# Softmax columns of an attention stage moved into PSUM, and its pooled normalisation moved to GpSimd

## The chip, the cores and the metric

The kernel runs on one core of a Trainium2 chip. The metric is the device time of one execution in microseconds (us), lower is better; a kernel's time is the median of its runs. PE is TensorE, ACT is ScalarE, DVE is VectorE, POOL is GpSimd and SP is SyncE, which issues the transfers.

## What is computed

Attention over 4 batches of 8 heads, 576 tokens of 64 numbers, in two parts: a local one in which each token sees its nearest neighbours, and one over tokens pooled by four. Two gated feed-forward layers follow, on 2304 tokens of 512 numbers with a hidden width of 1536.

```python
def sm_attn(qq, kk, vv):
    s = scale * np.matmul(qq, kk.transpose(0, 1, 3, 2))
    s = s - np.max(s, axis=-1, keepdims=True)
    a = np.exp(s)
    a = a / (np.sum(a, axis=-1, keepdims=True) + 1e-09)
    return np.matmul(a, vv)
out_d = sm_attn(q_d, k_d, v_d)             # means over 4 tokens each
out_up = np.repeat(out_d, factor, axis=2)
...
scores = np.where(mask, scores, -1000000000.0)      # mask: abs(i - j) < 4, then the same softmax
out_local = np.matmul(attn, v)
attn_out = out_up + out_local
...
gate = 1.0 / (1.0 + np.exp(-(x @ w_gate)))         # layer 1
x = gate * (x @ w_val) @ w_out
g = x @ w_gate2                                    # layer 2
y = g * (1.0 / (1.0 + np.exp(-g))) * (x @ w_val2) @ w_out2
```

## The kernel before, in words

**The attention stage** works in 16 units; a unit is one batch with two heads. For each head the local scores form five blocks of 116 queries by 122 keys, four "full" ones in PSUM banks 0 and 1 and a last one in banks 2 and 3, beside the pooled scores (two halves of 72 by 144). That makes 14 rows of softmax statistics per unit: ten local, four pooled (`LG` = 10, `ROWS` = 14). The engines' programs are written out by hand, each in its own order, and meet through semaphores:

- PE, `unit`: `scores_full` of unit u + 1, `weigh_full` and `turn_rest` of unit u - 1, `scores_rest` of u + 1, `turn_full` of u (transposes of the normalised blocks, head by head, each after its `normed`), `gather_v` of u (pooled V), `weigh_rest` of u - 1.
- ACT, `unit`: `take_full` (copies the transposed blocks out of PSUM), `exps_rest`, `take_rest` (L593 is its first copy), `exps_full` of u + 1 (L561). After some units, `split_b`: the rounded high part of one of the seven matrices made from the layer's input.
- DVE, `unit`: `top_full` (maxima, L713) and `negate` (bias product, L732) for u + 1; then for u `add_eps` (L738), `invert` (L743), three `norm_local` chunks of 4, 4 and 2 blocks (L748) and `norm_pooled` (L753); `top_rest` (L720, L722) and `negate` for u + 1; `copy_pooled` and `combine` of u - 1 (the sum of the two parts, L776); `take_v`. Maxima `top`, `total_eps` and `inv` are SBUF tiles, two copies each.
- POOL: `pool_qk(u + 2)` (L421, L423, L425: sums of four tokens of Q and K, wanted by `scores_rest`), and between units the low parts for the feed-forward layers: `split_a`, `split_s`, `split_b` (L476), `sum_t` (L492). In units 0, 1, 2, 7, 8 and 10 to 14 this work stands ahead of `pool_qk` and first waits in `normalized(u)` until DVE has done all four normalisations of unit u.
- SP: loads of Q, K and V four units ahead, stores of the finished units, and two half loads of the first feed-forward input.

**The feed-forward layers** run in 72 steps, each a seven-product (Strassen) form of a 2x2 block product, every product as three matmuls of high and low parts. For new weights POOL forms sums and low parts (`sum_s`, `split_a`, `split_s`, L457, `split_o`) before the products.

The lines that matter most to the change:

```python
nc.vector.tensor_tensor(bias[:, par, cols], top[:, par, cols], neg_scale[:, cols], ALU.mult)
nc.vector.tensor_tensor(p, p, inv[:, par, a:b].unsqueeze(2).to_broadcast([QB, b - a, KB]), ALU.mult)
pool.wait_ge(normed, 4 * (u + 1))
```

Of the kernel before, what the change touches and what calls it, by code (L numbers as in the profile page):

```python
# [15 lines left out]
POOLED = 4  # L16
# [34 lines left out]
SCORE_BANK = ((0, 1), (2, 3))  # L51
TURN_BANK = (4, 5, 4, 5)
# [6 lines left out]
EPS = 1e-9  # L59
NEG = -2.0 ** 33  # L60
# [48 lines left out]
def build(nc, qk_t, v_win, v_rows, constants, gathers, w_in, w_out, out):  # L109
    with ExitStack() as ctx:  # L110
# [29 lines left out]
        with ExitStack() as att:  # L140
# [12 lines left out]
            top = ab("top", [QB, 2, ROWS])  # L153
            bias = ab("bias", [QB, 2, ROWS])
            total = ab("total", [QB, 2, ROWS])
            total_eps = ab("total_eps", [QB, 2, ROWS])
            inv = ab("inv", [QB, 2, ROWS])
            neg_scale = ab("neg_scale", [QB, ROWS])
            repeats = ab("repeats", [QB, ROWS])
# [32 lines left out]
        normed = sem("normed")  # L192
        turned = sem("turned")
# [58 lines left out]
        def pooled_scores(head):  # L252
            return ps[0:QT, SCORE_BANK[1][head], POOL_COL:POOL_COL + 2 * SD]

# [158 lines left out]
        def _(pool):  # L413
# [81 lines left out]
            def normalized(u):  # L495

                pool.wait_ge(normed, 4 * (u + 1))
# [3 lines left out]
            for u in range(UNITS):  # L501
                if u == 0:
                    normalized(u)
                    split_a(0)
                if u == 1:
                    normalized(u)
                    split_s(0, 3, 5)
                if u == 2:
                    normalized(u)
                    split_s(0, 5, MATS)  # L510
                if u == 7:
                    normalized(u)
                    split_b(0, 0)
                if u == 8:
                    normalized(u)
                    split_b(0, 1)
                if u == 10:
                    normalized(u)
                    sum_t(0, 0)
                if u == 11:  # L520
                    normalized(u)
                    sum_t(0, 1)
                    split_b(0, 2)
                if u == 12:
                    normalized(u)
                    sum_t(0, 2)
                    split_b(0, 3)
                if u == 13:
                    normalized(u)
                    sum_t(0, 3)  # L530
                    split_b(0, 4)
                if u == 14:
                    normalized(u)
                    split_b(0, 5)
                if u + 2 < UNITS:
                    pool_qk((u + 2) // AHEAD, (u + 2) % AHEAD)
            normalized(UNITS - 1)
            split_b(0, 6)
# [169 lines left out]
        def _(dve):  # L708
            def top_full(u, par):
# [3 lines left out]
                nc.vector.tensor_reduce(top[:, par, 0:LA].rearrange("p (a g) -> p a g", g=FULL), s,  # L713
                                        AX.X, ALU.max).then_inc(maxed, 1)

            def top_rest(u, par):
# [3 lines left out]
                nc.vector.tensor_reduce(top[:, par, LA:LG], ps[0:QB, banks, LAST_COL:LAST_COL + KB], AX.X, ALU.max)  # L720
                s = ps[0:QT, banks, POOL_COL:POOL_COL + 2 * SD].rearrange("p a (g k) -> p a g k", k=SD)
                nc.vector.tensor_reduce(top[0:QT, par, LG:ROWS].rearrange("p (a g) -> p a g", g=2), s,  # L722
# [5 lines left out]
            def negate(u, rest, par):  # L728
# [3 lines left out]
                nc.vector.tensor_tensor(bias[:, par, cols], top[:, par, cols], neg_scale[:, cols],  # L732
# [522 lines left out]
```

## Time and profile before

| | |
|---|---|
| median of 3 runs | 970.88 us (969.59 to 972.11) |
| profiled execution, its own time | 972.81 us |
| its span, first to last instruction | 971.0 us, mean granted PE clock 0.995 |
| PE busy | 954.4 us (98%) |
| DVE busy | 740.5 us (76%) |
| ACT busy | 340.1 us (35%) |
| POOL busy | 310.4 us (32%) |

Busy shares are means over two stages with different limits: the attention stage takes the first 140 us or so, the feed-forward layers the rest. Matmuls are pipelined, so a busy PE is not PE at its peak. The granted clock is given as a share of the full 2.4 GHz. In a timeline row the numbers are the start and the length in us, "x3" means three instructions merged into a row, and the bracket at its end is the engine's idle time before it with the instruction that ended it.

### The profile page before, as it was taken

Reading aid. Unit: us, or ns where it says so; the run is one execution under the profiler, and the core shown is the slowest. Engines: PE = TensorE matmul, PEld = TensorE weight load, DVE = VectorE, ACT = ScalarE, POOL = GpSimd, SP = SyncE. Lnnn points to the kernel's source line nnn. Section 1 sums busy time; section 2 is a strip of 40 time slices with the busy share of each in tenths; the row PEclk is TensorE's granted clock in tenths of the full one; section 3 lists DMA queues with packets and bytes.
Section 4 is the critical chain, followed back from the end, with each engine's and each line's share of the span. In section 5 each row is a group of like instructions: output and inputs, shape, how many; then the busy total and the mean of one; then the engine's idle time right before and its main releaser. Section 6 shows DMA issues by size and latency. Waiting matters only on the chain.

```text
span 971.0 us, 16780 instructions
## 1 busy us (share of the span) xinstructions
PE 954.4 (98%) x6206; PEld 918.7 (95%) x6206; DVE 740.5 (76%) x1257; ACT 340.1 (35%) x861; POOL 310.4 (32%) x280
## 2 busy tenths in 40 slices
PE   8999899999999999999999999999999999999998
PEld 5777678999999999999999999999999999999998
DVE  5899967877767677667677788788787887777776
ACT  6798964444212122121122344442221222111111
POOL 4525758998500300003001678885003000000000
PEclk9899999999999999999999999999999999999999
DMA  7466449876796555776555787766965555765552
GB/s 280 155 235 224 159 157 358 329 299 262 300 358 230 195 205 219 283 262 234 196 195 195 263 324 281 291 261 244 347 233 195 203 207 218 269 232 205 195 195 87
DMA packets 44522, 232.60 MB, mean 240 GB/s; under 512 B 4768, under 2 KB 6048, under 8 KB 35232
## 3 DMA queue, kind: packets, MB, share of 16 engines
q1 hardware_dynamic: 44448, 231.63, 64.0%
q8 instruction: 44, 0.72, 0.3%
q14 instruction: 30, 0.25, 0.1%
HBM read 160.83 MB, written 70.78 MB: 239 GB/s over the span
## 4 chain that ended last, share of the span: by engine, by line
PE 88%; POOL 3%; DVE 3%; DMA 2%; issue 2%; ACT 1%; SPq 0%; POOLq 0%; DVEq 0%
PE ps L1106 17%; PE ps L1107 17%; PE ps L1108 17%; PE ps L1115 10%; PE ps L1117 10%; PE ps L1116 10%; PE ps L936 1%; DMA a_kept<-a_mat 1%; PE ps L973 1%; PE ps L930 1%; DMA x_raw<-activations 1%; DVE p_loc L748 1%; POOL x_raw L492 1%; PE ps L1003 1%; PE ps L1036 1%
## 5 line engine op out<-in xcount | busy, mean ns | idle before, releaser
L1106 PE MATMUL ps<-b_mat,a_mat 128*128 128x384 f32 x1008 | 337.7, 335 | 2.4 <-POOL a_mat L457 1.9
L1107 PE MATMUL ps<-b_mat,a_mat 128*128 128x384 f32 x1008 | 336.8, 334 | 0.0
L1108 PE MATMUL ps<-b_mat,a_mat 128*128 128x384 f32 x1008 | 336.8, 334 | 0.0
L694 ACT ACTIVATE ps<-gate 128x768 f32<-128x768 f32 x72 | 58.8, 816 | 400.4 <-DVE gate L875 400.3
L1106 PEld LDWEIGHTS ps<-b_mat,a_mat 128*128 128x128 f32 x1008 | 189.2, 188 | 4.7 <-POOL a_mat L457 2.8
L1115 PE MATMUL ps<-h_mat,o_mat 128*128 128x384 f32 x576 | 192.9, 335 | 0.3 <-DVE h_mat L817 0.2
L1117 PE MATMUL ps<-h_mat,o_mat 128*128 128x384 f32 x576 | 192.4, 334 | 0.0
L1116 PE MATMUL ps<-h_mat,o_mat 128*128 128x384 f32 x576 | 192.4, 334 | 0.0
L1107 PEld LDWEIGHTS ps<-b_mat,a_mat 128*128 128x128 f32 x1008 | 189.2, 188 | 0.0
L1108 PEld LDWEIGHTS ps<-b_mat,a_mat 128*128 128x128 f32 x1008 | 189.2, 188 | 0.0
L833 DVE TENSOR_TENSOR y_sum<-ps,y_sum 128x384 f32<-128x384 f32 x240 | 132.8, 554 | 65.1 <-PE ps L1117 65.1
L492 POOL TENSOR_TENSOR x_raw<-x_raw 128x384 f32<-128x384 f32 x48 | 50.6, 1077 | 247.8 <-DVE b_mat L807 233.5
L701 ACT ACTIVATE h_mat<-ps 128x768 fp32r<-128x768 f32 x72 | 58.6, 814 | 189.1 <-DVE ps L886 189.1
L1115 PEld LDWEIGHTS ps<-h_mat,o_mat 128*128 128x128 f32 x576 | 108.1, 188 | 1.5 <-DVE h_mat L817 1.4
L1116 PEld LDWEIGHTS ps<-h_mat,o_mat 128*128 128x128 f32 x576 | 108.1, 188 | 0.0
L1117 PEld LDWEIGHTS ps<-h_mat,o_mat 128*128 128x128 f32 x576 | 108.1, 188 | 0.0
L817 DVE TENSOR_TENSOR h_mat<-ps,h_mat 128x768 fp32r<-128x768 f32 x72 | 69.0, 958 | 31.4 <-ACT h_mat L701 31.4
L886 DVE TENSOR_TENSOR ps<-ps,value 128x768 f32<-128x768 f32 x72 | 69.6, 966 | 2.5
L875 DVE TENSOR_TENSOR gate<-ps,u 128x384 f32<-128x384 f32 x72 | 40.1, 558 | 33.3 <-PE ps L1108 33.2
L863 DVE TENSOR_TENSOR value<-ps,u 128x384 f32<-128x384 f32 x72 | 40.1, 558 | 32.0 <-PE ps L1108 31.8
L457 POOL TENSOR_TENSOR a_mat<-s_raw,a_mat 128x1024 fp32r<-128x1024 f32 (+1 forms) x25 | 57.8, 2312 | 5.4 <-DVE p_pool L753 5.4
L431 POOL TENSOR_TENSOR a_mat<-a_raw,a_mat 128x768 fp32r<-128x768 f32 x24 | 44.5, 1856 | 43.4 <-ACT a_mat L608 37.6
(91 smaller groups left out, 1156.1 us busy)
## 6 DMA issues: line engine op xcount, KB each, us to landing
a_mat<-a_kept SPq DMA_DIRECT2D x48, 1792.0 KB, 7.2
a_kept<-a_mat SPq DMA_DIRECT2D x24, 1792.0 KB, 7.6
o_mat<-o_kept SPq DMA_DIRECT2D x48, 512.0 KB, 7.5
a_raw<-in_w_in SPq DMA_DIRECT2D x24, 512.0 KB, 3.8
o_kept<-o_mat SPq DMA_DIRECT2D x24, 512.0 KB, 3.8
qk_in<-in_qk_t SPq DMA_DIRECT2D x16, 576.0 KB, 5.5
x_raw<-activations SPq DMA_DIRECT2D x5, 1536.0 KB, 11.6
o_raw<-in_w_out SPq DMA_DIRECT2D x24, 256.0 KB, 2.9
```

The costliest lines, as they stand in the source:

```text
L492: last = nc.gpsimd.tensor_tensor(dst[:, c], a[:, c], b[:, c], ALU.subtract)
L694: nc.scalar.activation(both, gate[:], ACT.Sigmoid).then_inc(sig_done, 1)
L701: nc.scalar.activation(h_mat[:, F % RING, 0].rearrange("p (a t) -> p a t", a=2), both, ACT.Copy).then_inc(h_hi_done, 1)
L817: nc.vector.tensor_tensor(lo, both, hi.bitcast(F32), ALU.subtract).then_inc(h_lo_done, 1)
L833: nc.vector.tensor_tensor(dst, src, dst, ALU.add).then_inc(y_added, 1)
L886: nc.vector.tensor_tensor(both, both, value[:], ALU.mult).then_inc(prod_done, 1)
L1106: nc.tensor.matmul(dst, w[:, 0, :], x[:, 0, :], start=(c == 0), stop=False)
L1107: nc.tensor.matmul(dst, w[:, 0, :], x[:, 1, :], start=False, stop=False)
L1108: last = nc.tensor.matmul(dst, w[:, 1, :], x[:, 0, :], start=False, stop=(c == 1))
L1115: nc.tensor.matmul(dst, w[:, 0, :], x[:, 0, :], start=start, stop=False)
L1116: nc.tensor.matmul(dst, w[:, 0, :], x[:, 1, :], start=False, stop=False)
L1117: return nc.tensor.matmul(dst, w[:, 1, :], x[:, 0, :], start=False, stop=stop)
```

## The change

- `top`, `total_eps` and `inv` are no longer SBUF tiles. The maxima of the full blocks lie in columns 488 and up of PSUM bank 0, those of the rest in bank 2, eps sums and local inverses in bank 6 behind the 464 columns of the local output. There is one copy of each, so `add_eps(u)` also waits for `weigh_full` of unit u - 1, which writes that bank.
- `invert` is two instructions: ten local inverses into PSUM, four pooled ones into the SBUF tile `inv_pool`.
- `norm_local` runs as two chunks, four blocks and six blocks. `normed` counts 2 a unit.
- `norm_pooled` is a GpSimd instruction; PE's `turn_rest` waits for its semaphore `pool_normed`.
- GpSimd's slot u is `norm_pooled(u)`, `pool_qk(u + 2)`, then the split work; the waits in `normalized` are gone. `split_s(0)` is one instruction, not two.
- The factor 4 for pooled sums (`repeats`) is gone; the host's gather constants carry 1/4.
- PE waits for DVE's memsets before the first scores.

```diff
@@ -49,6 +49,7 @@
...
 SCORE_BANK = ((0, 1), (2, 3))
+TOP_COL = FULL * KB
 TURN_BANK = (4, 5, 4, 5)
@@ -57,6 +58,8 @@
...
 EPS = 1e-9
+EPS_COL = SPLIT
+INV_COL = SPLIT + ROWS
 NEG = -2.0 ** 33
@@ -150,13 +153,10 @@
...
             pt_pool = ab("pt_pool", [QT, GG, 2, QT])
-            top = ab("top", [QB, 2, ROWS])
             bias = ab("bias", [QB, 2, ROWS])
             total = ab("total", [QB, 2, ROWS])
-            total_eps = ab("total_eps", [QB, 2, ROWS])
-            inv = ab("inv", [QB, 2, ROWS])
+            inv_pool = ab("inv_pool", [QT, 2, GG])
             neg_scale = ab("neg_scale", [QB, ROWS])
-            repeats = ab("repeats", [QB, ROWS])
             pooled_out = ab("pooled_out", [P, SD])
@@ -252,6 +254,11 @@
...
 
+        top_local = ps[0:QB, SCORE_BANK[0][0], TOP_COL:TOP_COL + LA]
+        top_last = ps[0:QB, SCORE_BANK[1][0], TOP_COL:TOP_COL + ROWS - LA]
+        total_eps = ps[0:QB, OUT_BANK[0], EPS_COL:EPS_COL + ROWS]
+        inv = ps[0:QB, OUT_BANK[0], INV_COL:INV_COL + ROWS]
+
         block = ctx.enter_context(nc.Block())
@@ -492,50 +499,42 @@
...
 
-            def normalized(u):
-
-                pool.wait_ge(normed, 4 * (u + 1))
+            def norm_pooled(u):
+
+                p = p_pool[:, u % 2]
+                pool.wait_ge(pool_inverted, u + 1)
+                nc.gpsimd.tensor_tensor(p, p, inv_pool[:, u % 2].unsqueeze(2).to_broadcast([QT, GG, SD]),
+                                        ALU.mult).then_inc(pool_normed, 1)
 
...
             for u in range(UNITS):
+                norm_pooled(u)
+                if u + 2 < UNITS:
+                    pool_qk((u + 2) // AHEAD, (u + 2) % AHEAD)
                 if u == 0:
-                    normalized(u)
                     split_a(0)
                 if u == 1:
-                    normalized(u)
-                    split_s(0, 3, 5)
-                if u == 2:
-                    normalized(u)
-                    split_s(0, 5, MATS)
+                    split_s(0)
                 if u == 7:
-                    normalized(u)
                     split_b(0, 0)
                 if u == 8:
-                    normalized(u)
                     split_b(0, 1)
                 if u == 10:
-                    normalized(u)
                     sum_t(0, 0)
                 if u == 11:
-                    normalized(u)
                     sum_t(0, 1)
...
                 if u == 12:
-                    normalized(u)
                     sum_t(0, 2)
...
                 if u == 13:
-                    normalized(u)
                     sum_t(0, 3)
...
                 if u == 14:
-                    normalized(u)
                     split_b(0, 5)
-                if u + 2 < UNITS:
-                    pool_qk((u + 2) // AHEAD, (u + 2) % AHEAD)
-            normalized(UNITS - 1)
-            split_b(0, 6)
+                if u == 15:
+                    split_b(0, 6)
             sum_s(1)
@@ -710,16 +709,16 @@
...
                 s = ps[0:QB, SCORE_BANK[0][0]:SCORE_BANK[0][1] + 1, 0:FULL * KB].rearrange("p a (g k) -> p a g k", k=KB)
-                nc.vector.tensor_reduce(top[:, par, 0:LA].rearrange("p (a g) -> p a g", g=FULL), s,
+                nc.vector.tensor_reduce(top_local.rearrange("p (a g) -> p a g", g=FULL), s,
                                         AX.X, ALU.max).then_inc(maxed, 1)
...
                 banks = slice(SCORE_BANK[1][0], SCORE_BANK[1][1] + 1)
-                nc.vector.tensor_reduce(top[:, par, LA:LG], ps[0:QB, banks, LAST_COL:LAST_COL + KB], AX.X, ALU.max)
+                nc.vector.tensor_reduce(top_last[:, 0:2], ps[0:QB, banks, LAST_COL:LAST_COL + KB], AX.X, ALU.max)
                 s = ps[0:QT, banks, POOL_COL:POOL_COL + 2 * SD].rearrange("p a (g k) -> p a g k", k=SD)
-                nc.vector.tensor_reduce(top[0:QT, par, LG:ROWS].rearrange("p (a g) -> p a g", g=2), s,
+                nc.vector.tensor_reduce(top_last[0:QT, 2:].rearrange("p (a g) -> p a g", g=2), s,
                                         AX.X, ALU.max).then_inc(maxed, 1)
@@ -729,28 +728,25 @@
...
                 cols = columns(rest)
-                nc.vector.tensor_tensor(bias[:, par, cols], top[:, par, cols], neg_scale[:, cols],
+                nc.vector.tensor_tensor(bias[:, par, cols], top_last if rest else top_local, neg_scale[:, cols],
                                         ALU.mult).then_inc(biased, 1)
...
                 dve.wait_ge(expd, 2 * u + 2)
-                nc.vector.scalar_tensor_tensor(total_eps[:, par], total[:, par], EPS, repeats[:],
-                                               ALU.add, ALU.mult).then_inc(eps_added, 1)
+                if not isinstance(u, int) or u > 0:
+                    dve.wait_ge(weighed, 2 * u - 1)
+                nc.vector.tensor_scalar_add(total_eps, total[:, par], EPS).then_inc(eps_added, 1)
 
...
                 dve.wait_ge(eps_added, u + 1)
-                nc.vector.reciprocal(inv[:, par], total_eps[:, par]).then_inc(inverted, 1)
+                nc.vector.reciprocal(inv[:, 0:LG], total_eps[:, 0:LG]).then_inc(inverted, 1)
+                nc.vector.reciprocal(inv_pool[:, par], total_eps[0:QT, LG:]).then_inc(pool_inverted, 1)
 
...
                 p = p_loc[:, par, a:b, :]
-                nc.vector.tensor_tensor(p, p, inv[:, par, a:b].unsqueeze(2).to_broadcast([QB, b - a, KB]),
-                                        ALU.mult).then_inc(normed, 1)
-
-            def norm_pooled(u, par):
-                p = p_pool[:, par]
-                nc.vector.tensor_tensor(p, p, inv[0:QT, par, LG:].unsqueeze(2).to_broadcast([QT, GG, SD]),
+                nc.vector.tensor_tensor(p, p, inv[:, a:b].unsqueeze(2).to_broadcast([QB, b - a, KB]),
                                         ALU.mult).then_inc(normed, 1)
@@ -789,9 +785,7 @@
...
                 norm_local(u, 0, FULL, par)
-                norm_local(u, FULL, LA, par)
-                norm_local(u, LA, LG, par)
-                norm_pooled(u, par)
+                norm_local(u, FULL, LG, par)
                 if after:
@@ -887,12 +881,10 @@
...
             nc.vector.memset(zeros[:], 0.0).then_inc(warm_zero, 1)
-            nc.vector.memset(top[:], 0.0)
+            nc.vector.memset(top_last, 0.0)
             nc.vector.memset(total[:], 1.0)
             nc.vector.memset(neg_scale[:, 0:LG], -SCALE)
-            nc.vector.memset(neg_scale[:, LG:], -POOL_SCALE)
-            nc.vector.memset(repeats[:, 0:LG], 1.0)
-            nc.vector.memset(repeats[:, LG:], float(POOLED)).then_inc(rows_set, 1)
+            nc.vector.memset(neg_scale[:, LG:], -POOL_SCALE).then_inc(rows_set, 1)
             dve.wait_ge(rows_set, 1)
@@ -965,7 +957,7 @@
...
                 for head in range(2):
-                    pe.wait_ge(normed, 4 * u + head + 1)
+                    pe.wait_ge(normed, 2 * u + head + 1)
 
@@ -976,7 +968,7 @@
...
 
-                pe.wait_ge(normed, 4 * u + 4)
+                pe.wait_ge(pool_normed, u + 1)
                 pe.wait_ge(pt_ready, 4 * u + 1)
@@ -1056,6 +1048,7 @@
...
             pe.wait_ge(const_ready, 1)
+            pe.wait_ge(rows_set, 1)
             scores_full(0, 0)
@@ -1225,10 +1218,10 @@
...
     for token in range(P):
-        gather[token, token // POOLED] = 1.0
+        gather[token, token // POOLED] = 1.0 / POOLED
     for n in range(2):
         for m in range(REST * POOLED):
-            gather[SEQ // 2 * n + 2 * P + m - K0[REST_BLOCK[n]], QUADS + REST * n + m // POOLED] = 1.0
+            gather[SEQ // 2 * n + 2 * P + m - K0[REST_BLOCK[n]], QUADS + REST * n + m // POOLED] = 1.0 / POOLED
```

GpSimd, slot 11 of the attention stage, first as it was (x_raw is the feed-forward input, b_mat its split parts, qk_sum pooled Q and K):

```order
L492 TENSOR_TENSOR x_raw<-x_raw 128x384 [waits t_sum,normed]
L492 TENSOR_TENSOR x_raw<-x_raw 128x384
L476 TENSOR_TENSOR b_mat<-x_raw,b_mat 128x384 [waits b_hi]
L476 TENSOR_TENSOR b_mat<-x_raw,b_mat 128x384
L421 TENSOR_TENSOR qk_sum<-qk_in 128x288 [waits scored,qk_loaded1]
L423 TENSOR_TENSOR qk_sum<-qk_sum,qk_in 128x288 [waits qk_step]
L425 TENSOR_TENSOR qk_sum<-qk_sum,qk_in 128x288 [waits qk_step]
L492 TENSOR_TENSOR x_raw<-x_raw 128x384 [waits b_lo,t_sum,normed]
```

The same slot in the changed kernel:

```order
L506 TENSOR_TENSOR p_pool<-p_pool,inv_pool 72x576 [waits pool_inverted]
L428 TENSOR_TENSOR qk_sum<-qk_in 128x288 [waits scored,qk_loaded1]
L430 TENSOR_TENSOR qk_sum<-qk_sum,qk_in 128x288 [waits qk_step]
L432 TENSOR_TENSOR qk_sum<-qk_sum,qk_in 128x288 [waits qk_step]
L499 TENSOR_TENSOR x_raw<-x_raw 128x384 [waits t_sum]
L499 TENSOR_TENSOR x_raw<-x_raw 128x384
L483 TENSOR_TENSOR b_mat<-x_raw,b_mat 128x384 [waits b_hi]
L483 TENSOR_TENSOR b_mat<-x_raw,b_mat 128x384
L506 TENSOR_TENSOR p_pool<-p_pool,inv_pool 72x576 [waits pool_inverted]
```

The pooled sums now come directly behind the new normalisation and ahead of the subtractions, and no instruction of the split work waits for `normed`.

VectorE, first unit of the loop up to the maxima of the rest, as it was:

```order
L713 TENSOR_REDUCE top<-ps 116x8 [waits scored]
L732 TENSOR_TENSOR bias<-top,neg_scale 116x8 [waits maxed]
L738 SCALAR_TENSOR_TENSOR total_eps<-total,repeats 116x14 [waits expd]
L743 RECIPROCAL inv<-total_eps 116x14 [waits eps_added]
L748 TENSOR_TENSOR p_loc<-p_loc,inv 116x488 [waits inverted] x2
L748 TENSOR_TENSOR p_loc<-p_loc,inv 116x244 [waits inverted]
L753 TENSOR_TENSOR p_pool<-p_pool,inv 72x576
L720 TENSOR_REDUCE top<-ps 116x2 [waits scored]
L722 TENSOR_REDUCE top<-ps 72x4
```

And in the changed kernel, where every operand called ps lies in PSUM:

```order
L712 TENSOR_REDUCE ps<-ps 116x8 [waits scored]
L731 TENSOR_TENSOR bias<-ps,neg_scale 116x8 [waits maxed]
L738 REGISTER_ALU [waits expd]
L739 TENSOR_SCALAR ps<-total 116x14 [waits weighed]
L743 RECIPROCAL ps<-ps 116x10 [waits eps_added]
L744 RECIPROCAL inv_pool<-ps 72x4
L749 TENSOR_TENSOR p_loc<-p_loc,ps 116x488 [waits inverted]
L749 TENSOR_TENSOR p_loc<-p_loc,ps 116x732 [waits inverted]
L719 TENSOR_REDUCE ps<-ps 116x2 [waits scored]
L721 TENSOR_REDUCE ps<-ps 72x4
```

The pooled normalisation has left the queue, the inverse has become two, and of the three local chunks the last two are one.

## Rows read from the trace of the kernel before

**Rows 1.** Windows: start:end, length, busy us and count by engine, clock, DMA share, GB/s
```profile
23.04:48.78 25.74, 24.06 (x268) 18.38 (x269) 22.00 (x47) 20.36 (x102) 13.66 (x15) 0.87 0.44 150
...
176.12:971.00 794.88, 791.21 (x4558) 789.52 (x4557) 597.58 (x970) 204.69 (x297) 210.33 (x176) 1.00 0.65 243
```

**Rows 2.** Timeline of ACT, attention stage: start us, length, line, operation, idle before
```profile
37.25 0.37 ACT L593 ACTIVATE pt_loc<-ps 122x232 f32<-122x232 f32 x1 [0.22 <-PE ps L989]
...
48.78 0.37 ACT L593 ACTIVATE pt_loc<-ps 122x232 f32<-122x232 f32 x1 [3.79 <-PE ps L989]
...
55.69 0.37 ACT L593 ACTIVATE pt_loc<-ps 122x232 f32<-122x232 f32 x1 [0.22 <-PE ps L989]
...
69.86 0.42 ACT L593 ACTIVATE pt_loc<-ps 122x232 f32<-122x232 f32 x1
...
77.10 0.50 ACT L593 ACTIVATE pt_loc<-ps 122x232 f32<-122x232 f32 x1
...
84.42 0.37 ACT L593 ACTIVATE pt_loc<-ps 122x232 f32<-122x232 f32 x1 [0.48 <-PE ps L989]
...
93.31 0.36 ACT L593 ACTIVATE pt_loc<-ps 122x232 f32<-122x232 f32 x1 [0.57 <-PE ps L989]
...
107.80 0.50 ACT L593 ACTIVATE pt_loc<-ps 122x232 f32<-122x232 f32 x1
...
116.67 0.36 ACT L593 ACTIVATE pt_loc<-ps 122x232 f32<-122x232 f32 x1 [1.25 <-PE ps L989]
...
126.72 0.36 ACT L593 ACTIVATE pt_loc<-ps 122x232 f32<-122x232 f32 x1 [2.23 <-PE ps L989]
```

**Rows 3.** Timeline of the quiet unit at 56 us, VectorE, PE and PE's weight load
```profile
56.09 1.57 DVE L748 TENSOR_TENSOR p_loc<-p_loc,inv 116x488 f32<-116x488 f32 x3
...
57.05 1.01 PE L973 MATMUL ps<-consts,p_loc 116*122 116x116 f32 x8
...
59.43 0.28 PEld L930 LDWEIGHTS ps<-consts_r 116*116 116x116 f32 x2 [0.24 <-ACT p_loc L561]
...
63.38 0.66 PE L960 MATMUL ps<-qk_sum 64*72 64x144 f32 x8
```

**Rows 4.** Timeline of VectorE, then of GpSimd, 36 to 40 us
```profile
37.05 0.64 DVE L732 TENSOR_TENSOR bias<-top,neg_scale 116x8 f32<-116x8 f32 x1
...
38.08 2.78 DVE L748 TENSOR_TENSOR p_loc<-p_loc,inv 116x488 f32<-116x488 f32 x3
...
36.95 0.72 POOL L421 TENSOR_TENSOR qk_sum<-qk_in 128x288 f32<-128x288 f32 x1
37.74 0.95 POOL L423 TENSOR_TENSOR qk_sum<-qk_sum,qk_in 128x288 f32<-128x288 f32 x1
38.77 1.25 POOL L425 TENSOR_TENSOR qk_sum<-qk_sum,qk_in 128x288 f32<-128x288 f32 x1
```

**Rows 5.** Timeline of PE, two of its waits in the attention stage
```profile
40.60 0.93 PE L973 MATMUL ps<-consts,p_loc 116*122 116x116 f32 x4 [0.64 <-DVE p_loc L748]
...
119.00 1.04 PE L960 MATMUL ps<-qk_sum 64*72 64x144 f32 x8 [1.40 <-POOL qk_sum L425]
```

**Rows 6.** Groups of VectorE by form, 0 to 137 us: busy us, mean ns, idle before
```profile
L753 DVE TENSOR_TENSOR p_pool<-p_pool,inv 72x576 f32<-72x576 f32 x16 | 11.9, 746 | 0.0
...
L722 DVE TENSOR_REDUCE top<-ps 72x4 f32<-72x576 f32 x16 | 11.9, 743 | 0.0
...
L743 DVE RECIPROCAL inv<-total_eps 116x14 f32<-116x14 f32 x16 | 3.9, 241 | 0.6
```

**Rows 7.** Groups of GpSimd by form, 0 to 170 us: busy us, mean ns
```profile
L431 POOL TENSOR_TENSOR a_mat<-a_raw,a_mat 128x768 fp32r<-128x768 f32 x4 | 7.4, 1842 | 7.5 <-DVE p_pool L753 5.8 <-ACT a_mat L608 1.7
...
L457 POOL TENSOR_TENSOR a_mat<-s_raw,a_mat 128x512 fp32r<-128x512 f32 x2 | 2.5, 1272 | 5.4 <-DVE p_pool L753 5.4
```

**Rows 8.** Timeline of ACT at 20.9 us
```profile
20.92 0.36 ACT L571 ACTIVATE p_loc<-ps,bias 116x122 f32<-116x122 f32 x1 [0.79 <-DVE bias L732]
```

**Rows 9.** Timeline of GpSimd, a split of slot 11
```profile
103.56 1.98 POOL L492 TENSOR_TENSOR x_raw<-x_raw 128x384 f32<-128x384 f32 x2 [2.88 <-DVE p_pool L753]
```

More of the change, by code:

```diff
@@ L192, in build @@
         normed = sem("normed")
+        pool_inverted = sem("pool_inverted")
+        pool_normed = sem("pool_normed")
         turned = sem("turned")
```

## The prediction

> **What bounds the kernel now.** I first read busy time and granted clock by stretch. From 176.12 us to the end PE is busy 791.2 of 794.9 us at clock 1.00 [rows 1]: the two feed-forward layers are full of matmuls, and the change touches none of their instructions. Whatever it does must happen in the attention stage, whose stretch from 23.04 to 48.78 us shows a mean clock of only 0.87.
>
> Next I read the stage unit by unit. The beat is the start of ACT's copy of the last local blocks (`take_rest`, L593), once per unit [rows 2]. Where nothing interferes the beat is 6.91 us (48.78 to 55.69), and 7.24 us (69.86 to 77.10) where ACT also splits a part of B, in `unit` after u = 6, 7 and 10 to 14. Other beats are far longer: 11.53 us (37.25 to 48.78), 8.89 (84.42 to 93.31), 8.87 (107.80 to 116.67) and 10.05 (116.67 to 126.72).
>
> What holds the quiet beat? In the quiet unit [rows 3] PE waits 0.24 us for ACT's exponentials (L561) before the next scores, and in rows 2 ACT waits 0.22 us for PE's `turn_rest` (L989) before its copy. So the loop is ACT exponentials, PE scores, PE `weigh_full`, PE `turn_rest`, ACT copies, exponentials again. VectorE is not on it: a faster VectorE gains nothing in a quiet unit.
>
> What stretches the others? VectorE's normalisations and bias products stand still while GpSimd works [rows 4]. The bias product, eight columns, took 0.64 us and ended when GpSimd's L421 (36.95 + 0.72) ended; the three local chunks took 2.78 us instead of 1.57 [rows 3] while L423 and L425 ran. PE then waited 0.64 us for the second chunk [rows 5], and in this stretch the granted clock fell towards the lower of its levels (2.4 to 1.2 GHz), which is why one late unit cost 4.6 us and not one. The second costly place has another cause: PE waited 1.40 us at 119.00 for the pooled K and Q of GpSimd [rows 5], which does its splits ahead of the pooling and first waits for `normed`; a low clock followed there too.
>
> **The change, part by part.**
>
> *Operands into PSUM.* Maxima, sums and inverses leave SBUF, so bias product, inverse and local normalisation have one SBUF tensor at most. Both kinds of stretched row have two SBUF tensors. The reductions, which read PSUM alone, average 743 ns for 576 columns although GpSimd ran beside several of them, as fast as the pooled normalisation at its quiet 746 [rows 6]. I take it that the stretching goes. Worth, by beats [rows 2]: 11.53 - 6.92 = 4.61; 7.32 - 6.92 = 0.40 (77.10 to 84.42); 8.89 - 6.92 = 1.97; sum 6.98 us. Bounds: nothing, if the stretching has another cause, and these 6.98 us.
>
> *The fixed price of a PSUM operand.* Six instructions of a unit change their place. By rows 6 a PSUM source costs nothing extra (743 against 746 ns); I take 0, with the difference of the two rows (3 ns, either sign) as the bounds. The Trainium skill's page "VectorE: DVE Perf Modes", section "The TRN2 errata — SBUF-src ops pay a fixed extra latency per instruction", speaks against the change: it gives 120 cycles fixed for a PSUM source and 58 for an SBUF source, an estimated 65 ns more for each, 0.26 us on the four up to the second chunk; over nine plain units some 2 us, and the time would be 962.7. No such step shows in rows 6, so it gets no term.
>
> *Pooled normalisation to GpSimd.* VectorE loses an instruction of 746 ns, about 0.66 on its queue, and gains a second inverse, of four columns (0.1 to 0.24 us, 14 columns taking 241 ns [rows 6]). GpSimd gets 72x576. Between its own 512 columns at 1272 ns and 768 at 1842 ns [rows 7] that is 1.42 us; bounds 1.27 and 1.84. The reader is PE's `turn_rest` one unit later. Normalisation begins at 56.09 in the quiet unit [rows 3], the pooled inverse is there 0.2 later, GpSimd ends at 57.7; ACT's copy behind the next `turn_rest` starts one beat after 55.69, at 62.6 [rows 2], so PE needs it by about 62.2: 4.5 us of cover. Free while GpSimd is on time. VectorE's 0.5 us net counts once, at the start: ACT stood 0.79 us for the bias at 20.92 [rows 8], behind the chunks and the pooled part; gain 0.5 (bounds 0 and 0.79).
>
> *GpSimd's order.* A slot is now normalise (1.42), pool K and Q of unit u + 2 (0.72 + 0.95 + 0.94 with gaps, 2.7), then splits. Pooling ends at 56.3 + 1.42 + 2.7 = 60.4; PE wants it at 63.38 [rows 3]: 2.9 us of cover in a plain unit and about 3.2 in a long one. In slots 11, 12 and 13 `sum_t` and `split_b` follow, two 128x384 subtractions each, 1.98 us the pair [rows 9]: the slot needs 8.1 us and the beat gives 7.24. GpSimd is 0.9 us late after slot 11, 1.7 after 12, 2.6 after 13; the last pooling is in slot 13, 1.7 late, inside 3.2. So PE's wait at 119.00 goes, worth 8.87 - 7.24 = 1.63 and 10.05 - 7.24 = 2.81, together 4.44 us. Bounds: 0 if the slot stays too long, and 4.44. The transposes ahead of B's splits keep 2 to 4 us towards ACT by the same sum. As GpSimd is the tightest new queue I take off 0.5. SP's order is untouched, and the loads of K and Q that GpSimd awaits land before it comes to them, as it now arrives later.
>
> *Two chunks in place of three.* The second chunk grows from 488 to 732 columns, 0.25 us more, and the second inverse lies ahead: it ends 0.35 to 0.5 us later. PE starts `turn_full` at 57.05 and reaches its second head 0.47 later [rows 3], some 0.2 after the chunk is done now. PE will wait about 0.2 us there, mostly covered by the 0.24 it waits for ACT afterwards. I put 0.07 us on each of nine plain units, 0.6; bounds 0 and 0.25 each, 2.2.
>
> *Edits at nothing.* The new wait of the eps sum for `weigh_full`: PE does that right behind the scores that release VectorE's next maxima, 976 columns, which at the 743 ns for 576 of rows 6 are over 1.1 us; uncovered it would put some tenths on VectorE's chain, and the same 0.24 us of PE's would lie over them. PE's wait for the memsets: they are long over when the constants arrive. Fewer memsets, and the factor 1/4 moved to the gather constants: no instruction on the path. Behind the stage the split chain of GpSimd feeds the first feed-forward steps; it now starts with the 1.42 us normalisation where it waited before, and loses nothing; I put 0.3 us there.
>
> **Sum.** 6.98 + 4.44 + 0.5 = 11.9 gained, 0.6 + 0.5 + 0.3 = 1.4 lost: 10.5 net. The profiled execution took 972.8 us, so 962.3. It stands 1.9 above the median of the runs, 970.9; against the median 960.4.
>
> **Rivals.**
> 1. *The clock still falls once.* The small wait ahead of the second head remains, and a low stretch can follow from it. For: two falls in this trace followed waits of 0.64 and 1.40. Against: the wait I expect is 0.2. One fall gives back 4.6: 965.0. Chance 0.11.
> 2. *GpSimd becomes the bound in slots 11 to 13.* If its new operation took over 2.2 us and not 1.42, its lateness (1.6 a slot) would use up the 3.2 us of cover by slot 13. For: its own row for 768 columns is at 1.84 [rows 7], and no row has a broadcast operand. It would give back up to the 4.4 us: 964.8. Chance 0.07.
> 3. *The change doesn't do what it says:* VectorE's instructions still stop beside GpSimd, now for PSUM operands too. With the normalisation added to GpSimd more pairs meet; the 7.0 us stay lost, and as PE's late gap is then likely to stay as well, 970. For: the trace has none of these instructions with PSUM inverses. Against: the reductions of rows 6. By the Trainium skill's page "SBUF — State Buffer", section "Who interferes with whom", only a VectorE instruction with two SBUF inputs blocks against a GpSimd read, and whoever comes second waits for the whole of the other; the rows agree (0.64 us of bias product, ending with L421). Chance 0.05.
> 4. *Slower.* The longer second chunk makes PE stop in every unit and keeps the clock low through the stage. One unit with low clock cost 4.61 [rows 2], so from the third such unit on the change loses; with four it is 970.9 - 11.9 + 18.4 = 977. Against: PE would also have to stop as long as at 40.60, and its wait moves by 0.2, not 0.6. Chance 0.03.
>
> **How the numbers follow.** The forecast has 0.74. The range goes down to 957.7 (no loss at all, and another 1.3 for the scatter of the runs) and up to 966.0, with rivals 1 and 2 inside. A measurement tells about 0.3%, 2.9 us. Faster by more: forecast, rivals 1 and 2, 0.92. Within: rival 3, 0.05. Slower: rival 4, 0.03.
>
> **What would show it.** Right: local chunks of about 0.66 and 0.91 us with the same minimum and maximum; bias products all near 0.17; beats of L593's counterpart at 6.9 to 7.0 and 7.2 to 7.3 us all through; the pooled normalisation near 1.42 us on GpSimd, no PE wait for pooled K and Q; clock 1.00 in the whole stage; the part behind the stage as long as now. Wrong: a row of VectorE that ends with a row of GpSimd; a pooled normalisation over 2.2 us; a clock under 0.95 in some unit; or a gain that is there at the end of the stage and gone at 176 us.

## The result and the profile after

The changed kernel took 963.75 us (962.75 to 968.52, 13 runs) where the kernel before took 971.16 us (969.59 to 978.08, 13 runs): a ratio of 0.9921 [0.9903, 0.9940], 0.8% faster. The profiled execution of after took 962.79 us with a span of 961.0; beside that of before (972.81 and 971.0) the gain is 10.0 us. The difference of 2.6 between 10.0 and the 7.4 of the medians is mostly the execution that was profiled before, 1.65 above its median, and after's, 0.96 below.

The first view is windows again. Line one is the attention stage from ACT's first copy to its last (fifteen beats; L593 has become L592), of after, line two the part behind it.

```profile
21.44:131.40 109.96, 107.38 (x1328) 82.63 (x1326) 85.61 (x206) 100.62 (x475) 76.59 (x81) 1.00 0.59 205
166.00:961.00 795.00, 791.13 (x4557) 789.31 (x4556) 597.28 (x969) 204.39 (x297) 209.99 (x176) 1.00 0.65 243
```

The same fifteen beats of before:

```profile
23.04:141.74 118.70, 111.18 (x1322) 85.86 (x1323) 104.50 (x221) 101.47 (x478) 62.32 (x68) 0.96 0.55 190
```

The stage's beats lost 118.70 - 109.96 = 8.74 us. The clock is 1.00 where it was 0.96, and PE, with the same matmuls, is busy 3.8 us less. Ahead of the first copy 23.04 - 21.44 = 1.60 us went, and behind the last one 0.34 came back: 10.0 in all. The feed-forward part is 795.00 us long, 794.88 before [rows 1].

VectorE by form, 0 to 131.4 us of after (busy us, mean ns, idle before), then GpSimd to 160 us:

```profile
L712 DVE TENSOR_REDUCE ps<-ps 116x8 f32<-116x976 f32 x16 | 18.9, 1182 | 6.7 <-PE ps L928 6.2
L749 DVE TENSOR_TENSOR p_loc<-p_loc,ps 116x732 f32<-116x732 f32 x16 | 14.5, 909 | 0.0
L721 DVE TENSOR_REDUCE ps<-ps 72x4 f32<-72x576 f32 x16 | 12.0, 752 | 0.0
L749 DVE TENSOR_TENSOR p_loc<-p_loc,ps 116x488 f32<-116x488 f32 x16 | 10.6, 662 | 0.0
...
L743 DVE RECIPROCAL ps<-ps 116x10 f32<-116x10 f32 x16 | 3.7, 229 | 0.6
...
L731 DVE TENSOR_TENSOR bias<-ps,neg_scale 116x8 f32<-116x8 f32 x16 | 2.7, 167 | 0.6
...
L744 DVE RECIPROCAL inv_pool<-ps 72x4 f32<-72x4 f32 x16 | 2.4, 148 | 0.0
```
```profile
L506 POOL TENSOR_TENSOR p_pool<-p_pool,inv_pool 72x576 f32<-72x576 f32 x16 | 18.3, 1143 | 32.3 <-DVE inv_pool L744 32.3
```

The bias product averages 167 ns and each of the 32 took 164 to 168; in [rows 4] one took 0.64 us. The chunks took 661 to 911 ns, with nothing stretched. GpSimd's pooled normalisation takes 1.14 us. So what was said of single instructions came true. Of the beats this is not so: the plain ones are 7.02 to 7.30 us, not 6.9 to 7.0, and one is 7.60; those with ACT's split are 7.23 to 7.44, the last but one 7.95. The chain of waits of after, in a plain unit whose beat was 7.30 (start, us, what), shows the path:

```profile
48.75 1.19 DVE ps L712
...
50.31 0.19 DVE ps L739
...
50.52 0.23 DVE ps L743
...
50.84 0.53 issue
51.36 0.92 DVE p_loc L749
52.29 0.04 issue
52.33 0.61 PE ps L965 x4
...
54.98 1.03 PE ps L928 x16
```

From PE's local scores (L928) the chain goes over VectorE, maxima, eps sum, inverse and both chunks, and comes back to PE at the second head's transposes (L965), which lead to the next scores. The weight load there waits in most units (timeline, then the sum of such waits from 20 to 150 us: total, times, longest):

```profile
52.33 0.39 PEld L965 LDWEIGHTS ps<-consts,p_loc 116*122 116x122 f32 x4 [0.36 <-DVE p_loc L749]
```
```profile
PEld ps L965 <- DVE p_loc L749: 5.7, 18, 0.6
```

### The profile page after: what moved, and what is told of

The parts are those of the page before. It is cut to its first block, busy times and chain, and to the rows that moved or that the text cites. A ratio compares the mean times of both kernels' runs of the same rounds, so it can differ in the third digit from the quotient of the medians.

```text
span 961.0 us, 16784 instructions
## 1 busy us (share of the span) xinstructions
PE 949.0 (99%) x6206; PEld 913.8 (95%) x6206; DVE 719.4 (75%) x1239; ACT 339.0 (35%) x861; POOL 326.1 (34%) x295
## 4 chain that ended last, share of the span: by engine, by line
PE 88%; ACT 6%; DVE 2%; DMA 2%; POOL 1%; issue 1%; SPq 0%; DVEq 0%; POOLq 0%
PE ps L1099 17%; PE ps L1101 17%; PE ps L1100 17%; PE ps L1108 10%; PE ps L1110 10%; PE ps L1109 10%; ACT p_loc L560 2%; DMA a_kept<-a_mat 1%; ACT p_pool L577 1%; PE ps L928 1%; PE ps L965 1%; PE ps L995 1%; DVE p_loc L749 1%; ACT pt_loc L586 1%; PE ps L922 1%
## 5 line engine op out<-in xcount | busy, mean ns | idle before, releaser
L464 POOL TENSOR_TENSOR a_mat<-s_raw,a_mat 128x1024 fp32r<-128x1024 f32 x24 | 57.6, 2399 | 0.0
```

Source lines behind the costliest of these rows:

```text
L464: last = nc.gpsimd.tensor_tensor(mat[:, 1, a:b].rearrange("p a c n -> p (a c n)"), s_raw[:, F % 2, 1, a:b].rearrange("p a c n -> p (a c n) ...
```

## The experiments

Two theories stood after the first look. By the first, all of the gain came from VectorE's operands in PSUM and from GpSimd's order, and the merged chunk took back more than forecast. By the second, moving the pooled normalisation off VectorE had done it, VectorE being on the chain of waits after all. Each beat sum below is that of the fifteen beats, as above.

**The operands alone** (`psum_only`): the kernel before with maxima, eps sums and inverses in PSUM columns (so the eps sum waits for `weigh_full`), three chunks, GpSimd untouched. It also has the moved factor 1/4 and PE's wait for the memsets, and `weigh_full` waits for the normalisations, as the inverses lie in its bank.

```diff
-            top = ab("top", [QB, 2, ROWS])
-            total_eps = ab("total_eps", [QB, 2, ROWS])
-            inv = ab("inv", [QB, 2, ROWS])
...
+        top_local = ps[0:QB, SCORE_BANK[0][0], TOP_COL:TOP_COL + LA]
+        top_last = ps[0:QB, SCORE_BANK[1][0], TOP_COL:TOP_COL + ROWS - LA]
+        total_eps = ps[0:QB, OUT_BANK[0], EPS_COL:EPS_COL + ROWS]
+        inv = ps[0:QB, OUT_BANK[0], INV_COL:INV_COL + ROWS]
```

> The kernel before with only the operands moved: maxima, eps sums and inverses in PSUM columns, all normalisations still on VectorE, GpSimd's order and its waits for normed as before. Port theory (VectorE stalls beside GpSimd only where it has two SBUF operands): local chunks and bias products have one length each (0.66 and 0.40 us, 0.17 us), the long beats at units 3 and 9 go, PE's waits for pooled K and Q near 119 us stay; 965 to 967 us. Rival (the gain is GpSimd's order and VectorE's lighter load, not the place of the operands): chunks still up to 1.4 us, 970 to 972 us.

Measured: 963.97 us against 972.10, ratio 0.9924 [0.9902, 0.9945], 1 us under what was expected. Its beats:

```profile
21.91:131.90 109.99, 106.08 (x1328) 82.88 (x1326) 96.14 (x221) 100.77 (x476) 61.02 (x68) 1.00 0.60 205
```

That is 8.71 us off the stage: the long beats 11.53 and 8.89 [rows 2] became 6.95 and 6.93, and 10.05 became 7.34. Plain beats are 6.92 and 6.93, so neither the PSUM operands nor the eps sum's new wait costs a plain unit anything. PE still waits for pooled K and Q, three times (start, us, what ended its wait):

```profile
102.27 0.71 PE L963 MATMUL ps<-qk_sum 64*72 64x144 f32 x8 [1.40 <-POOL qk_sum L429]
...
117.92 0.71 PE L963 MATMUL ps<-qk_sum 64*72 64x144 f32 x8 [1.19 <-POOL qk_sum L429]
```

The kernel with one part of the change is as fast as the one with all of it. So the rest must gain and lose. One caution belongs to the 8.71 us: PE's busy time fell by 5.1 us in it (111.18 to 106.08), mostly the price of the clock's falls in before, and this execution had none. Of the ten executions of `psum_only`, four had a mean clock of 0.996 and took 966.4 to 969.2 us; the other six took 962.4 to 964.1. So the operands alone don't keep the clock up each time.

**The order alone** (`order_only`): the kernel before, with only GpSimd's slots in the new order and without `normalized`.

```diff
             for u in range(UNITS):
+                if u + 2 < UNITS:
+                    pool_qk((u + 2) // AHEAD, (u + 2) % AHEAD)
                 if u == 0:
-                    normalized(u)
                     split_a(0)
...
-                if u + 2 < UNITS:
-                    pool_qk((u + 2) // AHEAD, (u + 2) % AHEAD)
```

> The kernel before with only GpSimd's order changed: pooled K and Q first in each slot, then the split work, no wait for normed; operands in SBUF, normalisations on VectorE. Port theory: PE's wait for pooled K and Q goes (up to 4.4 us), but the split work now meets the local chunks in more units, so chunks of over 1 us appear in most units from 7 on; 968 to 976 us. Rival (the order carries the gain): 963 to 966 us.

Measured: 980.19 us, ratio 1.0081 [1.0051, 1.0110], slower, and by more than expected. With SBUF operands, GpSimd's work now meets VectorE's at other moments. Its timeline shows two of these meetings, in the start (VectorE, then GpSimd):

```profile
16.06 1.53 DVE L716 TENSOR_TENSOR bias<-top,neg_scale 116x8 f32<-116x8 f32 x1
...
21.08 2.91 DVE L737 TENSOR_TENSOR p_pool<-p_pool,inv 72x576 f32<-72x576 f32 x1
```
```profile
15.77 1.80 POOL L431 TENSOR_TENSOR a_mat<-a_raw,a_mat 128x768 fp32r<-128x768 f32 x1
...
20.85 2.53 POOL L457 TENSOR_TENSOR a_mat<-s_raw,a_mat 128x1024 fp32r<-128x1024 f32 x1
```

The eight-column product took 1.53 us and ended at 17.59, GpSimd's split at 17.57; the pooled normalisation took 2.91 instead of 0.75. The first copy came at 27.43 and the beats sum to 122.37, at a mean clock of 0.96.

**Operands and order** (`psum_order`): both edits above, pooled normalisation still on VectorE.

> Both parts together, operands in PSUM and GpSimd's new order, the pooled normalisation still on VectorE, three local chunks. Port theory with the pooled normalisation off the path: same as the changed kernel or a little less, 962 to 964 us, beats of 6.9 and 7.2 us. Rival (the pooled normalisation on GpSimd is what frees the units): 967 us or more.

Measured: 961.93 us, ratio 0.9889 [0.9864, 0.9913]; beats 107.63, so the order is worth 109.99 - 107.63 = 2.36 us on top of the operands. PE's waits for pooled K and Q are gone, and the late beats 8.68 and 8.95 became 7.29 and 7.95. Over all executions, whatever their clock, the means are 972.6 for the kernel before, 965.3 for `psum_only` and 962.0 for `psum_order`: 7.3 us for the operands and 3.3 for the order, the last from ten and four executions.

**All but the operands** (`sbuf`): the changed kernel with the three kinds of columns in SBUF tiles.

```diff
+            top = ab("top", [QB, ROWS])
+            total_eps = ab("total_eps", [QB, ROWS])
+            inv = ab("inv", [QB, ROWS])
...
-        top_local = ps[0:QB, SCORE_BANK[0][0], TOP_COL:TOP_COL + LA]
-        top_last = ps[0:QB, SCORE_BANK[1][0], TOP_COL:TOP_COL + ROWS - LA]
-        total_eps = ps[0:QB, OUT_BANK[0], EPS_COL:EPS_COL + ROWS]
-        inv = ps[0:QB, OUT_BANK[0], INV_COL:INV_COL + ROWS]
+        top_local = top[:, 0:LA]
+        top_last = top[:, LA:ROWS]
```

> The changed kernel with maxima, eps sums and inverses back in SBUF tiles, one copy each, all else as changed. Port theory: GpSimd's pooled normalisation starts together with the first local chunk in every unit, so one of the two stands for about 1.1 us in each of 16 units, and bias products are stretched again; 975 to 985 us, chunks up to 1.8 us. Rival (the place does not matter): 963 to 965 us, all chunks 0.66 and 0.91 us.

Measured: 991.65 us, ratio 1.0197 [1.0171, 1.0224], slower by more than expected; a mean clock of 0.94 in the stage is part of it. The second chunk by form (busy us, mean ns of one), then one unit, VectorE and GpSimd:

```profile
L750 DVE TENSOR_TENSOR p_loc<-p_loc,inv 116x732 f32<-116x732 f32 x16 | 33.4, 2086 | 0.0
```
```profile
58.23 2.45 DVE L750 TENSOR_TENSOR p_loc<-p_loc,inv 116x488 f32<-116x488 f32 x2
...
61.70 0.61 DVE L732 TENSOR_TENSOR bias<-top,neg_scale 116x6 f32<-116x6 f32 x1
```
```profile
58.31 1.59 POOL L507 TENSOR_TENSOR p_pool<-p_pool,inv_pool 72x576 f32<-72x576 f32 x1 [3.22 <-DVE inv_pool L745]
59.87 1.38 POOL L429 TENSOR_TENSOR qk_sum<-qk_in 128x288 f32<-128x288 f32 x1
61.33 0.95 POOL L431 TENSOR_TENSOR qk_sum<-qk_sum,qk_in 128x288 f32<-128x288 f32 x1
```

Here both engines are held. VectorE's two chunks (0.66 and 0.91 alone) and GpSimd's two instructions (1.14 and 0.70 alone) have 3.41 us of work between them and end 61.25 - 58.23 = 3.02 us after the start: little runs side by side. The bias product ends at 62.31, with L431 at 62.28. The chunk that averages 909 ns in after averages 2086 here, and PE waits 17.3 us for chunks between 20 and 150 us. With one SBUF operand on VectorE, all three stretches are gone; that is the mechanism of the change.

**The merged chunk** (`three`, beside `again`, the changed kernel once more): the changed kernel with three chunks, PE's counts to match. As the third chunk reads inverses in bank 6, the next `weigh_full`, which writes there, waits for it.

```diff
-                norm_local(u, FULL, LG, par)
+                norm_local(u, FULL, LA, par)
+                norm_local(u, LA, LG, par)
```

> The changed kernel with the local chunks 4, 4 and 2 blocks as before (the next weigh_full waits for the third). Theory (PE stands before the second head because the merged chunk of 732 columns ends 0.25 us later, and nothing covers it, as PE's own chain sets the quiet beat): quiet beats fall from 7.04 to 7.3 us to 6.92 to 7.1, PE's waits for the local chunks from 9.8 us in sum to about 5; 1 to 2 us below the changed kernel. Rival (the wait is covered elsewhere): within 0.3 us of it.

> The changed kernel once more, as the yardstick of this group: 963 to 964 us, 7 to 8 us below the kernel before.

Measured: `three` 962.19 us, 0.9905 [0.9889, 0.9921]; `again` 965.37 us, 0.9935 [0.9916, 0.9954]. Beats of the two:

```profile
21.33:128.72 107.39, 106.29 (x1328) 82.81 (x1326) 86.56 (x221) 100.40 (x476) 76.72 (x81) 1.00 0.61 210
```
```profile
23.09:133.02 109.93, 107.27 (x1328) 82.62 (x1326) 85.38 (x205) 100.82 (x475) 76.75 (x81) 1.00 0.60 205
```

`again` repeats after's 109.96 within 0.03, beat by beat within 0.1 us; `three` is 2.54 below it, with plain beats of 6.90 to 6.93 and none above 7.3 but the 7.95. The weight load's waits for chunks fall from 5.7 us in 18 places to 1.7 in 6. Its chain of waits in a plain unit stays on PE:

```profile
49.93 0.49 PE ps L953 x8
50.42 0.97 PE ps L966 x8
...
53.42 1.03 PE ps L929 x16
54.45 0.94 PE ps L998 x16
```

Part of `again`'s higher median may be its clock: in the profiled execution it fell to 0.83 from 15 to 25 us, and the mean clock was under 1.00 in three of six (spans 961.7, 965.0 and 965.4; the others 960.5, 963.3 and 963.8), for `three` in none. By time the two intervals overlap slightly; the beats decide. After, `again` and `moments` (below) have 109.93 to 109.96, and the four kernels with three chunks and the new order 107.4 to 107.6.

`psum_order` and `three` differ by the engine of the pooled normalisation, and by the second inverse that goes with it: 107.63 against 107.39. Moving it to GpSimd is worth 0.24 us of the stage, and by time nothing (intervals 0.9864 to 0.9913 and 0.9889 to 0.9921). The second theory falls.

**The pooled inverse later** (`three_late`): as `three`, with the four pooled inverses behind the second chunk.

```diff
                 norm_local(u, FULL, LA, par)
+                invert_pooled(u, par)
                 norm_local(u, LA, LG, par)
```

> As the kernel with three chunks, and the pooled inverse behind the second chunk: the local chunks start 0.13 us earlier, GpSimd's normalisation 1.2 us later inside its 4.5 us of cover. Theory: another 0.5 to 1.5 us less than with three chunks alone, 960.5 to 962 us. Rival (GpSimd has no such cover in slots 11 to 13): PE waits for pooled K and Q near 110 us and the time is above the changed kernel's.

Measured: 961.91 us, 0.9898 [0.9881, 0.9915]; beats 107.53 against 107.39. The further 0.5 to 1.5 us did not come: in `three` the second chunk already ends in time for most units.

**The waits put back** (`moments`): the changed kernel with `normalized(u)` ahead of the split work again.

```diff
+            def normalized(u):
+
+                pool.wait_ge(normed, 2 * (u + 1))
...
                 if u == 0:
+                    normalized(u)
                     split_a(0)
```

> The changed kernel with GpSimd's waits for the local normalisation put back ahead of its split work (behind the pooled sums). Theory (the moments no longer matter once the operands are in PSUM, as the pooled sums are ahead of them and the chunks end before the pooled normalisation and sums do): within 0.5 us of the changed kernel. Rival (freedom from the moments is part of the gain): 2 us or more slower.

Measured: 963.13 us, 0.9907 [0.9892, 0.9923]; beats 109.96, as after. That GpSimd's preparations wait for no moment of VectorE is worth nothing: they stand behind `norm_pooled` and `pool_qk`, and by then the chunks are done.

**One spare instruction** (`pad` and `three_pad`). In after VectorE stands still ahead of three eps sums, with no releaser shown, and these are in the beats of 7.60, 7.30 and 7.28. `again` and `moments` have the same three and `sbuf` has five (0.49, then 0.16 to 0.17), while `three` and `psum_only` have none.

```profile
35.96 0.18 DVE L739 TENSOR_SCALAR ps<-total 116x14 f32<-116x14 f32 x1 [0.49 <-issue]
...
50.31 0.18 DVE L739 TENSOR_SCALAR ps<-total 116x14 f32<-116x14 f32 x1 [0.17 <-issue]
...
79.56 0.18 DVE L739 TENSOR_SCALAR ps<-total 116x14 f32<-116x14 f32 x1 [0.16 <-issue]
```

To tell the pauses from the chunk's own cost, the changed kernel (`pad`) and `three` (`three_pad`) got one more instruction in VectorE's loop:

```diff
+                nc.vector.memset(spare[:], 0.0)
                 if before:
                     copy_pooled(u - 1)
```

> The changed kernel with one more VectorE instruction in each unit, a memset of one unused column, placed where VectorE next waits for PE (ahead of copy_pooled), so that its loop has as many instructions as with three chunks. If the pauses of 0.49, 0.17 and 0.16 us ahead of the eps sum in three of the loop's odd units, and so the beat of 7.60, hang on where the loop's code lies, they move or vanish: the fifteen beats sum to about 109.1 us, and the beats that had them are 7.0 to 7.2. If they belong to the merged chunk's lateness itself, they stay where they are and the beats sum to 109.9 to 110.0. In both cases the weight load of the second head goes on waiting for the chunk in most units.

> The kernel with three chunks and the same spare memset, one instruction more than either. If such pauses hang on where the code lies, they could appear here, but this kernel's VectorE has about 0.15 us or more to spare, so that only the 0.49 would show in a beat (107.4 to 107.8 in all). If they belong to the merged chunk, the beats are as with three chunks, 107.4 to 107.5, with no pause ahead of the eps sum.

Measured: 963.78 us, 0.9936 [0.9914, 0.9957], and 963.44 us, 0.9917 [0.9895, 0.9938]. In `pad` the pauses are gone, no eps sum waiting for anything but ACT or PE, and the three beats are 7.18, 7.16 and 7.16; the fifteen sum to 109.22. PE's weight load waits on:

```profile
PEld ps L967 <- DVE p_loc L750: 5.4, 17, 0.6
```

`three_pad` has 107.54, as `three`. So of the 2.57 us between `three` and after, about 0.74 go with the pauses (0.68 of it in the three beats): one more instruction takes them away with the merged chunk left as it is. The rest, 109.22 - 107.54 = 1.68, is the chunk's. The times of whole executions, which scatter by 2 to 5 us, don't show this 0.74.

## Why the prediction was right, and where it was not

It said 960.4 us, within 957.7 to 966.0, and faster; 963.75 is in the range and 3.4 us above the number. Against its own execution it forecast 10.5 us, and 10.0 came. That these lie so close is partly luck. Operands and start gave 1.7 and 1.1 us more than forecast, the order and the chunks 1.6 and 2.0 less. By steps:

| step | forecast | measured | from |
|---|---|---|---|
| operands into PSUM | +6.98 | +8.71 | before, `psum_only` |
| fixed price of a PSUM operand | 0 | nothing in a plain beat | `psum_only` |
| GpSimd's order | +4.44, less 0.5 | +2.36 | `psum_only`, `psum_order` |
| pooled normalisation on GpSimd | 0 | +0.24 | `psum_order`, `three` |
| two chunks | -0.6 | -2.57, of it -0.74 for the pauses | `three`, after, `pad` |
| start | +0.5 | +1.60 | first copy |
| behind the last copy | -0.3 | -0.34 | the rest of the span |

**Operands: right, and too small.** The two beats of 11.53 and 8.89 gave 6.54 of the 6.58 forecast for them; the 0.40 of the beat of 7.32 did not come (7.29 with nothing stretched; ACT is still late there from its split in the beat before, and the eps sum waits 0.43 us for it). What was missed is the beat of 10.05: I gave it to GpSimd's order, and in `psum_only` it is 7.34, 2.71 less. But 1.05 of that came back: the later beat of 7.90 grew to 8.95, as a wait for pooled K and Q moved there. The rest is mostly a beat of 7.30 at the start of the stage.

**Order: right in its mechanism, mis-sized for that reason.** PE's waits at 119.00 [rows 5] went, and slots 12 to 14 of GpSimd now start back to back, as the lateness sum had it; such a slot took 7.7 us where 8.1 were forecast. The low clock behind the wait at 119.00 is counted with the operands above only because `psum_only`'s profiled execution shows none. Which edit removes it is not shown: the clock fell behind the wait of 1.40 at 119.00, but not behind one of 1.59 at 110.51 of the same execution, nor behind `psum_only`'s 1.40 and 1.19. `order_only` shows what the step left unsaid: it held only because the operands had moved first. Alone it loses.

**Two chunks: the step that failed.** "PE will wait about 0.2 us there, mostly covered by the 0.24 it waits for ACT afterwards." The wait was near its size (0.36 in the row above, a unit with a pause of 0.17), but nothing covered it. The 0.24 of [rows 3] is a wait of the weight load, whose work lies beside matmuls. It was no idle time of PE, whose matmuls of the same moment follow each other without a gap (58.79 + 0.66 = 59.45):

```profile
58.79 0.66 PE L1036 MATMUL ps<-pt_pool,v_sum 72*64 72x144 f32 x8
59.43 0.70 PE L930 MATMUL ps<-consts_r 116*116 116x488 f32 x2
```

Before's own chain of waits says the same. In the quiet unit it runs on PE alone, not over ACT, and in the next one it goes over VectorE:

```profile
56.62 0.49 PE ps L960 x8
57.12 0.94 PE ps L973 x8
...
61.20 1.19 DVE top L713
...
62.70 0.25 DVE inv L743
...
62.98 1.06 DVE p_loc L748
64.04 0.12 issue
64.16 1.12 PE ps L973 x8
```

In that next unit, though, VectorE was itself held: its three chunks took 1.95 us and not 1.57 and began while GpSimd's L425 ran (VectorE, then GpSimd). So this chain does not yet say how near VectorE is to the path:

```profile
62.98 1.95 DVE L748 TENSOR_TENSOR p_loc<-p_loc,inv 116x488 f32<-116x488 f32 x3
```
```profile
62.56 0.94 POOL L425 TENSOR_TENSOR qk_sum<-qk_sum,qk_in 128x288 f32<-128x288 f32 x1
```

The beats of `pad` show it. With VectorE on the path and no pauses, its plain beats behind the first are 7.03 to 7.18 us; less the 0.25 us by which the chunk grew, VectorE's loop is an estimated 6.8 to 6.9, beside 6.91 for PE's. So "VectorE is not on it" was true with next to nothing to spare, and 0.25 us more in the second chunk made VectorE's loop decide. That cost 1.68 us, inside the 2.2 given as the bound but nearly three times the 0.6 taken. The pauses, 0.74 us more, were in no term: they come with after's stream of VectorE instructions (`sbuf` has it too), and they count because VectorE is on the path. They lie in the first unit of a pass of VectorE's loop, two units to a pass; in the first units of the other passes the eps sum waits for ACT or PE at that point. What VectorE does in them stays open.

**PSUM's fixed price: right.** `sbuf` and after run the same instructions on the two places. The maxima took 1173 ns with their result in SBUF and 1182 in PSUM, the pooled ones 740 and 752, the ten inverses 216 and 229, the four pooled ones, whose source alone differs, 116 and 148, the 488 columns 667 and 662. The largest difference is 32 ns. The Trainium skill's page "VectorE: DVE Perf Modes", section "The TRN2 errata — SBUF-src ops pay a fixed extra latency per instruction", would give an estimated 65 ns for each PSUM source; no pair of these rows shows as much.

**Pooled normalisation: cover right, size wrong.** It took 1.14 us, under my lower bound of 1.27. That bound came from instructions with two full operands [rows 7], and this one spreads four numbers over 576 columns. The cover of 4.5 us held, but the operation gained nothing either, as VectorE's queue had 18 us of waits for PE at L761 behind it.

**Start: right place, too small.** Three bias products ahead of the first copy took 0.36, 0.62 and 0.90 us in before and take 0.17, 0.16 and 0.16; that makes up to 1.4 us, and I had counted the pooled part alone. But the first copy moved between 21.3 and 24.4 us over executions with the same beats, so 1.60 is no firm number.

**Rivals.** The clock fell in some executions (rival 1): in `again`'s start, as seen. Three of after's thirteen times lie at 967.0 to 968.5, with a mean clock of 0.998, and the other ten, at 1.000, between 962.7 and 964.8; where the clock fell in the three is not known. GpSimd as the bound (rival 2) did not come. That the stretching would stay (rival 3) is refuted by after's rows. The Trainium skill's page "SBUF — State Buffer", section "Who interferes with whom", on which that rival leaned for its argument against, holds here: instructions with two SBUF inputs were held and those with one were not. The section names a second case beside this one, VectorE's two-port modes, which the prediction's "only" leaves out; no run here tests it. Rival 4 had the right place and the wrong size: PE was held in most units, yet the clock stayed at 1.00 in the stage.

**The best version** takes the change without the merged chunk: `three` (0.9905 [0.9889, 0.9921]), `three_late` (0.9898 [0.9881, 0.9915]) or `psum_order` (0.9889 [0.9864, 0.9913]). All three are at 962 us and can't be told apart by time; beside `again` `three` is 3.2 us ahead by medians and 2.54 by beats.

## What to carry to other kernels

When GpSimd works beside VectorE, look for VectorE instructions with two SBUF inputs that end together with one of GpSimd, and move the small one of their operands into PSUM; do that before giving GpSimd more work or another order, which by itself can lose. Before an instruction is made longer, work out by how much its engine is off the path, and look for that slack in PE's own rows: a wait of the weight load is no slack of PE, and an engine that is off the path by 0.1 us is on it after the edit. Read a unit whose instructions are not themselves held. Take a clock fall out of a stage's beats before sharing its gain among edits, as any of them may remove it.

## What the runs showed of the hardware

The holding goes both ways. In `sbuf` GpSimd's pooled normalisation averages 1593 ns against 1143 in after, and its first pooling instruction 1340 against 708, so giving GpSimd work that meets VectorE's costs GpSimd too. And a multiplication of 72x576 by a spread operand runs on GpSimd in 1143 ns, faster than 1272 ns for 512 columns with two full operands (on 128 partitions, result in fp32r) [rows 7]; on VectorE it took 746 [rows 6]. Last, one 59 ns instruction more in VectorE's loop took away pauses of 0.49, 0.17 and 0.16 us: where an engine is on the path, a change of its instruction count is worth a look at its unexplained idle time.
